# A gated linear-attention kernel with two expert layers: the first pair's steps get a second key buffer and a third value buffer

**Trace summary.** One profiled execution on the slowest core, in us unless ns is written; L12 is line 12 of the kernel. 1 busy time (PEld: TensorE's weight loads), 2 busy tenths in 40 slices (PEclk: granted clock), 3 DMA queues, 4 the chain that ended last, 5 costly groups with the idle time before them and its releaser, 6 DMA issues. The chain is left out here.

```text
span 1497.5 us, 26564 instructions
## 1 busy us (share of the span) xinstructions
PE 1186.0 (79%) x7793; PEld 1070.3 (71%) x7794; DVE 778.0 (52%) x1397; ACT 463.1 (31%) x867; POOL 463.2 (31%) x416
## 2 busy tenths in 40 slices
PE   0005877655887479999999945899999999999997
PEld 0004776644887358989999935798888989899996
DVE  7989699988333774422222259824253342522221
ACT  4107433147222412323232332222222222222221
POOL 2108423039010123332232200224243433433331
PEclk9999678778899579999999977899999999999998
DMA  9202573212676323111110033123414132211110
GB/s 290 52 0 92 164 247 75 71 60 87 180 198 174 127 95 117 32 37 36 37 37 22 9 131 130 43 70 124 146 63 138 57 132 91 99 61 59 54 37 1
DMA packets 106855, 137.56 MB, mean 92 GB/s; under 512 B 60678, under 2 KB 82909, under 8 KB 106288
## 3 DMA queue, kind: packets, MB, share of 16 engines
q1 hardware_dynamic: 86960, 89.54, 19.7%
q0 software_dynamic: 15520, 37.89, 7.8%
q10 hardware_dynamic: 4320, 9.44, 1.9%
HBM read 100.66 MB, written 35.78 MB: 91 GB/s over the span
## 5 line engine op out<-in xcount | busy, mean ns | idle before, releaser
L1158 PE MATMUL G<-WH,hH 128*128 x688 | 240.4, 349 | 9.9 <-DVE hL L1526 9.9
L1158 PE MATMUL G<-WLr,hH 128*128 x688 | 233.4, 339 | 0.0
L1158 PE MATMUL G<-WH,hL 128*128 x688 | 233.1, 339 | 0.0
L1142 PE MATMUL G<-WH,xH 128*128 x516 | 215.0, 417 | 16.7 <-DVE xL L1519 11.2
L1142 PE MATMUL G<-WLr,xH 128*128 x516 | 206.8, 401 | 0.0
L1142 PE MATMUL G<-WH,xL 128*128 x516 | 206.6, 400 | 0.0
L1247 ACT ACTIVATE hH<-TH 128x512 fp32r<-128x512 f32 x172 | 93.5, 596 | 354.9 <-PE TH L1167 354.9
L1252 ACT ACTIVATE room<-G 128x512 f32<-128x512 f32 x172 | 102.9, 598 | 279.5 <-PE G L1142 279.5
L1073 POOL DMA_INDIRECT xg<-x,idx x86 | 110.4, 1284 | 215.5 <-PE TX L1129 111.6
L1519 DVE TENSOR_TENSOR xL<-TX,xH 128x384 fp32r<-128x384 f32 x86 | 47.9, 556 | 245.5 <-ACT xH L1242 245.0
L1158 PEld LDWEIGHTS G<-WH,hH 128*128 128x128 f32 x688 | 129.9, 189 | 12.0 <-issue 12.0
(11 more groups left out here) (268 smaller groups left out, 2020.0 us busy)
## 6 DMA issues: line engine op xcount, KB each, us to landing
WL<-in_moe_w_dram SPq DMA_DIRECT2D x20, 1536.0 KB
k_scaled<-stage SPq DMA_DIRECT2D x32, 288.0 KB, 2.1
WL<-in_moe_w_dram ACTq DMA_DIRECT2D x6, 1536.0 KB
KN<-k_scaled SPq DMA_DIRECT2D x21, 288.0 KB, 3.8
WL<-in_a_re_dram SPq DMA_DIRECT2D x16, 288.0 KB, 4.8
WL<-in_a_im_dram SPq DMA_DIRECT2D x16, 288.0 KB, 5.7
WL<-in_q_dram SPq DMA_DIRECT2D x2, 2304.0 KB, 11.8
WL<-in_k_dram SPq DMA_DIRECT2D x2, 2304.0 KB, 14.2
```

What stands on the lines that cost most here:

```text
L1142: m = pe.matmul(G1[j][:], x[:, k * 128:(k + 1) * 128], w[:, bass.ds(slot, 1), at], start=(n == 0), stop=(n == 3 * KD - 1))
L1158: m = pe.matmul(G2[:, 0:DM], x[:, k * 128:(k + 1) * 128], w[:, bass.ds(slot, 1), at], start=(n == 0), stop=(n == 3 * KF - 1))
```

**Timings so far.**

| | us |
|---|---|
| median of three runs | 1501.69 |
| the profiled execution's own time | 1499.21 |
| span of its trace | 1497.5 |
| PE busy, all of the span | 1186.0 |
| DVE busy, all of the span | 778.0 |
| first pair's steps (masks of P to the last link's copy) | 166 to 316 |
| DVE busy in 200 to 250 of the span | 49.34 |

**Task.**

```python
mag = np.sqrt(a_re * a_re + a_im * a_im)
scale = np.minimum(mag, 0.999) / (mag + 1e-06)
a_re_n, a_im_n = (a_re * scale, a_im * scale)
for t in range(S):                      # S = 768
    ar, ai = (a_re_n[:, :, t, :, None], a_im_n[:, :, t, :, None])
    new_re = ar * S_re - ai * S_im
    new_im = ar * S_im + ai * S_re
    kv = np.einsum('bhd,bhe->bhde', k[:, :, t], v[:, :, t])
    S_re, S_im = (new_re + kv, new_im)
    y[:, :, t] = np.einsum('bhd,bhde->bhe', q[:, :, t], S_re)
...
x = _moe_ref(x=x, **moe_kwargs)         # 8 experts, one for each token
return _moe2_ref(x=x, **moe2_kwargs)    # 8 experts, two for each token
```

**Patch.** In the first pair the last quarter of K's room (token positions 72 to 95) becomes a second key buffer and a third value buffer once the staging has read it. The second pair's K is therefore loaded in two transfers: three quarters where the whole was loaded, and the rest (`load_rest_of_k`) after the first pair's states are done; GpSimd's last staging slices wait for it. Key and value loads of both pairs go two steps ahead. VectorE clears the pad rows of the new buffers ahead of the first pair's first mask, as it did for the second pair.

```diff
-        late_k = flat[:, 2304 - H * W2:2304].rearrange("p (h x) -> p h x", x=W2)
-        late_v = flat[:, 2304 - H * W2 - DM:2304 - H * W2].rearrange("p (h d) -> p h d", d=D)
-        first_v = [V_all[:, i] for i in range(2)]
-        KN_of, V_of = [[KN_all], [KN_all, late_k]], [first_v, first_v + [late_v]]
+        LATE = H * W2 + DM
+        CUT = C - LATE // D
+        late = [K[:, CUT:, :].rearrange("p j d -> p (j d)"), flat[:, 2304 - LATE:2304]]
+        late_k = [r[:, DM:].rearrange("p (h x) -> p h x", x=W2) for r in late]
+        late_v = [r[:, 0:DM].rearrange("p (h d) -> p h d", d=D) for r in late]
+        KN_of = [[KN_all, late_k[u]] for u in range(NU)]
+        V_of = [[V_all[:, 0], V_all[:, 1], late_v[u]] for u in range(NU)]
...
                 if k_too:
-                    sp.dma_start(K.rearrange("p a b -> p (a b)"), k_v[u]).then_inc(s_qk, 16)
+                    sp.dma_start(K[:, 0:CUT].rearrange("p a b -> p (a b)"), k_v[u, :, 0:CUT * D]).then_inc(s_qk, 16)
+
+            def load_rest_of_k(u):
+                if u:
+                    sp.wait_ge(s_y, u * STEPS - 1)
+                    sp.wait_ge(s_x, u * STEPS - 1)
+                sp.dma_start(K[:, CUT:].rearrange("p a b -> p (a b)"), k_v[u, :, CUT * D:]).then_inc(s_k_rest, 16)
...
-                if g >= 2 and slot < 2:
-                    last = g - (2 if u == 0 or n < 3 else 3)
-                    sp.wait_ge(s_y, last + 1)
-                    sp.wait_ge(s_x, last + 1)
-                elif u and n >= 3:
+                if g >= 3:
                     sp.wait_ge(s_y, g - 2)
                     sp.wait_ge(s_x, g - 2)
...
-                if u == 0 and n or u and n == 0:
-                    sp.wait_ge(s_x, u * STEPS + n)
-                elif u and n >= 2:
+                if n >= 2:
                     sp.wait_ge(s_x, u * STEPS + n - 1)
+                elif u and n == 0:
+                    sp.wait_ge(s_x, u * STEPS)
...
                 load_k(u, 0)
+                if u == 0:
+                    load_v(u, 1)
+                sp.wait_ge(s_t, staged((u + 1) * NST - 1))
                 if u:
                     load_v(u, 1)
-                    sp.wait_ge(s_t, staged(NU * NST - 1))
-                    load_k(u, 1)
+                load_k(u, 1)
                 for n in range(STEPS):
-                    if n + 1 + u < STEPS:
-                        load_v(u, n + 1 + u)
-                    elif u + 1 < NU:
+                    if n + 2 < STEPS:
+                        load_v(u, n + 2)
+                    elif n + 2 == STEPS and u + 1 < NU:
                         load_v(u + 1, 0)
...
-                    if n + 1 + u < STATE_STEPS:
-                        load_k(u, n + 1 + u)
+                    if n + 2 < STATE_STEPS:
+                        load_k(u, n + 2)
...
+                if u + 1 < NU:
+                    load_rest_of_k(u + 1)
...
+                        if m * STJ + STJ > CUT:
+                            g.wait_ge(s_k_rest, 16 * (u + 1))
...
-                if u:
-                    for i in range(2):
-                        dve.wait_ge(s_ks[i], 16 * (NST // 2) * NU)
-                    dve.wait_ge(s_t, staged(NU * NST - 1))
-                    dve.memset(flat[PAD, 2304 - H * W2 - DM:2304], 0.0).then_inc(s_late, 1)
+                for i in range(2):
+                    dve.wait_ge(s_ks[i], 16 * (NST // 2) * (u + 1))
+                dve.wait_ge(s_t, staged((u + 1) * NST - 1))
+                dve.memset(late[u][PAD], 0.0).then_inc(s_late, 1)
```

More of the change, by code:

```diff
@@ L134, in attention_phase @@
         s_late = sem("s_late")
+        s_k_rest = sem("s_k_rest")
         s_wg = sem("s_wg")
@@ L200, in v_at @@
         def v_at(u, n):
-            slot = n % (2 + u)
-            return slot, n // (2 + u) + 1 + (STEPS // 2 if u and slot < 2 else 0)
+            g = u * STEPS + n
+            return g % 3, g // 3 + 1
         def k_at(u, n):
-            slot = n % (1 + u)
-            return slot, n // (1 + u) + 1 + (STATE_STEPS if u and slot == 0 else 0)
+            return n % 2, n // 2 + 1 + u * STATE_STEPS // 2
         FIRST_LINK = {n + 3: i for n, i in enumerate((1, 4, 7, 11, 14, 17, 20, 25, 28, 31, 36, 41, 46, MID + 1))}
@@ L298, in _ @@
             load_qk(0, True, True)
+            load_rest_of_k(0)
             load_v(0, 0)
@@ L789, in outputs_and_states @@
                     v_now = V_of[u][v_slot]
-                    if u and n == 1:
-                        pe.wait_ge(s_late, 1)
+                    if n == 1:
+                        pe.wait_ge(s_late, u + 1)
                     pe.wait_ge(s_v[v_slot], 16 * loads)
```

**Forecast.** In the first pair's steps the end was taken to hang on VectorE, not the loads. 1501.7 - 4 (waits gone) + 0.2 (clear) = 1497.9 us; predicted 1498 us, range 1491 to 1504 us.

**Effect.** The kernel needs nearly the same time, 0.21% less.

The changed kernel takes 1498.35 us, the median of 20 runs (1493.54 to 1501.58), against 1500.86 us for 20 runs of the kernel before. The ratio is 0.9979, with a 95% interval of 0.9970 to 0.9989: faster by 3.2 us (1.7 to 4.5), a fifth of a per cent; the two medians differ by 2.5 us. Timed again, 11 runs against 17 of the kernel before, it was 0.9981 (0.9970 to 0.9991).

What follows compares the result with a forecast made beforehand.

Steps and rivals of the forecast that it cites:

- The main cause: First pair, steps 1 and 3: second key buffer removes X's waits for W, 2.90 and 1.44 us, 4.3 us together.
- That only these waits count: First pair: of TensorE's 16.9 us waiting for KN, only 5.0 us in 4 waits reach VectorE; the rest hides.
- What comes back: First steps: 4 of 5 us gone; the rest returns as two more loads stand before the first decays.
- The start: Before the first scores: clearing the new pad rows falls into VectorE's 1.18 us wait, counted as 0.2 us.
- The rest of K: Second pair: loaded at about 311 us, needed for the twelfth of sixteen slices after 340 us: no cost.
- Carried to the end: After the first pair: second pair already looked two steps ahead, expert layers untouched, so the gain reaches the kernel's end.

Runs made afterwards that it cites:

- the repeat: The whole change, unaltered, timed once more against the kernel before: 1498.39 us, ratio 0.9981 (0.9970 to 0.9991).

**Why the prediction was right.**

The forecast was 1498 us, 3.8 us less than before and within half a per cent; measured were 1498.35 us and a gain of 0.21%, which is 3.2 us (2.5 between the medians). That the level came out within 0.4 us is luck: the sum started from 1501.7 us, the median of three runs, where 20 runs gave 1500.86.

**The main cause.** Before it updates the state X, VectorE no longer waits at steps 1 and 3 of the first pair for the state increment W, which TensorE couldn't make because the one key buffer was reloaded too late. These waits were 2.90 and 1.44 us, 4.3 us together, and both are gone in the two traces of the changed kernel; by what came back, the end of the second pair's scan, on which the rest hangs, was 2.84 us earlier in the one and 0.65 us in the other. With the second key buffer and no third value buffer the wait at step 1 was gone too, and the scan of the second pair ended 2.07 us earlier; with the third value buffer alone the wait came back as 2.84 us, and the scan ended 0.24 us later. This is shown by where things stand in single traces. The times don't show it: 0.9995 of the kernel before with the key buffer (0.9985 to 1.0005), 0.9998 with the value buffer (0.9984 to 1.0012).

**That only these waits count.** The prediction said that TensorE's 16.9 us of waits for keys would bring only the 5.0 us that reach VectorE, since VectorE is full from 200 us on. This held in the first trace of the change: the lead over the kernel before is made by step 4 and stays within 0.1 us through step 12, while VectorE is busy for 49.34 us of 50 as before. In the second trace VectorE had one more wait, 1.07 us for the swapped state at step 4, and was busy for 48.27 us; from there the lead, 0.3 us, stayed within 0.1 us as well.

**What comes back: the cause was wrong, and the size right in one trace of three.** I let 1 us return by the decays, whose squares and roots the first normalising needs. Their first four transfers were indeed issued 2.0 to 3.6 us later (167.34 to 170.42 us, 165.36 to 166.83 before), but VectorE didn't wait for them: the first normalising started right behind X of step 1, at 179.02 us. What returned is VectorE's wait for the swapped halves of the state. Before, it is one wait of 2.93 us, at step 0; the changed kernel has 1.00 us beyond that in its first trace, 3.11 in its second, and 4.69 with the clear moved to GpSimd. The lead at the end of the second pair's scan and these waits add up to nearly the same in all three: 2.84 + 1.00 = 3.8, 0.65 + 3.11 = 3.8, and -1.22 + 4.69 = 3.5 us. So early keys and values were worth 3.5 to 3.8 us net of the late start, and the swap took between 1 and nearly 5 us back, differently from run to run. That the forecast's 1 us fits the first trace is luck. (In the first trace the waits for W that went, 4.6 us with step 13's, less the 1.75 us of the late start would be 2.9; the other 0.9 is at step 1, where one VectorE operation of the normalising took 1.54 us before, beside a GpSimd operation, and 0.46 us after.) With the key buffer alone there was no wait for the swap beyond that of step 0.

The two small transfers of a swap share SyncE's queue with the decays and Q. From 165 to 205 us their median time from issue to landing was 2.5 us before, 4.9 after and 5.0 in the repeat:

```profile
XS<-X SPq DMA_DIRECT2D x8, 72.0 KB, 4.9
```

The Trainium skill, page "DMA: Bandwidth & Descriptors", section "Queues, rings and completion order", says that each DMA engine takes the descriptors of one issuing engine's ring in order. From that it would follow that a small transfer stands behind the large ones issued ahead of it. The traces agree in that the swap's landing time doubled while the DMA share of 180 to 205 us went from 0.94 to 1.08; with the key buffer alone the two were 2.7 us and 0.99, with the value buffer alone 3.0 us and 0.97. With the clear on GpSimd, where VectorE waited longest for the swap, they were 4.0 us and 1.07, so the median doesn't rank the waits. No run here moved the swap to another queue, so that this is the mechanism was not tried.

**The start.** The clear was counted as 0.2 us, since it falls into a wait for scores. Put into the kernel before alone, it delayed the first update of X by 0.44 us and the scan's end by 0.26 us: right. Not foreseen, and counted as nothing, was that the first X is 1.75 us late. Most of that isn't the clear, for with the clear on GpSimd the first X was as late (172.99 us, 173.08 with the change). It goes with TensorE's granted clock, which from 167 to 170 us was 0.61 after the change and 1.00 before: the first scores, 32 matmuls, took 4.53 us and 3.13 us.

**The rest of K.** It was counted as no cost, and there is none: its transfer was issued at 301.90 us, and GpSimd has no wait for it in the second pair's staging. My time for the issue, 311 us, was too late, and the slice that needs it first is the thirteenth (a slice has 6 positions, and the rest starts at 72), not the twelfth; neither cost anything.

**Carried to the end.** This was the assumption with the least behind it. Making VectorE clear nine times in place of once moved the first X by 10.95 us, the scan's end by 9.3 us and the kernel's time by 10.7 us, so the first pair's time does reach the end. What stays open is why the times show 3 us twice while the traces' lead at the scan's end is 2.84 and 0.65 us. The stages behind wander: from the scan's end to the end of the trace it was 1181.2 us before, 1183.1 and 1181.3 in the two traces of the change, 1178.6 with the clear alone and 1184.0 with the key buffer alone. With the clear alone, whose scan ended 0.26 us late, the twentieth tile of the first expert layer still began 2.70 us earlier than before, nearly as in the two traces of the change (3.06 and 3.25 us). Single traces can't split 3 us behind the first pair; the two timings together can only say that it is there. TensorE's clock over the whole kernel doesn't explain it: in the second timing its mean was 0.9226 in the runs before and 0.9215 in those of the change. And the keys were never timed beside the whole change, so that they bring all of the 3 us in time is not shown.

**What to carry to other kernels.**

A wait of an engine off the bound is worth only the part that ends as a wait of the bounding engine: here 5 of 16.9 us, and nearly all in the first steps, before the interleaved work filled VectorE. Where a wait is taken away by earlier transfers, look next at the small transfer on the critical chain that shares their queue: here it took over part of the wait. For a change of 0.2%, compare where a stage ends in the traces, and test by a deliberate delay whether that stage's time reaches the end.

**What the runs showed of the hardware.**

**TensorE's clock at one place differs from run to run of the same work.** Up to the first scores, all these kernels do nearly the same on TensorE, yet the granted clock from 167 to 170 us was 1.00 (the upper level, 2.4 GHz) before, with the key buffer alone and with the clear alone, 0.80 with the value buffer alone, 0.61 and 0.58 in the two traces of the change, 0.54 with the clear on GpSimd and 0.50 (the lower level, 1.2 GHz) with the clear nine times. The first update of the state X was at 171.3 to 171.8 us in the traces with 1.00 and at 172.7 to 173.1 us in the others (but for the nine clears, which hold it themselves). So the three traces without the third value buffer had 1.00 and the five with it less. But they differ already before anything is loaded into a new buffer, which is at 165.0 us at the earliest: from 161 to 163 us the clock was 0.50 to 0.55 in the three whose scores then ran at 1.00, and 1.00 in four of the other five (0.50 with the nine clears). The low stretch lay at another place, ahead of the scores or in them. Whether that is chance, eight traces can't tell.

**A VectorE operation can be held as long as GpSimd's beside it.** The product that opens a normalising took 0.44 us at step 1 and 2.45 us at step 3 of the changed kernel:

```profile
179.02 0.44 DVE L587 TENSOR_TENSOR both<-stage 128x288 f32<-128x288 f32 x1
...
196.52 2.45 DVE L587 TENSOR_TENSOR both<-stage 128x288 f32<-128x288 f32 x1
```

GpSimd, in the same trace, ran two operations on end from 196.34 to 198.65 us:

```profile
196.34 0.95 POOL L435 TENSOR_TENSOR sq<-X,Gd 96x384 f32<-96x384 f32 x1 [6.73 <-DVE X L694]
197.26 1.39 POOL L427 TENSOR_TENSOR stage<-stage 128x576 f32<-128x576 f32 x1
```

The Trainium skill, page "GPSIMD Engine Reference", section "Specifications", says that the two share their way to the buffer memory and contend where a VectorE instruction has two inputs there. This product has two, and it ended 0.3 us after GpSimd did. The same product at step 3 of the kernel before ran from 199.69 to 200.80 us and also ended 0.3 us after GpSimd's operation (199.52 to 200.49 us). At step 1 of the changed kernel it began 0.16 us ahead of GpSimd's (179.18 us) and was not held. So VectorE's busy time holds some waiting as well, and "full" from 200 us on isn't all its own work.
